# Full-width counting matmuls in the threshold search of an expert-choice kernel

### What does this kernel compute?

```python
# attention: B, H, S, D = 4, 8, 768, 48 ; its output becomes x, 3072 tokens x 384
for t in range(S):
    y[:, :, t] = einsum('bhd,bhde->bhe', rt, state + cur)
    state = wt[:, :, :, None] * state + einsum('bhd,bhe->bhde', kt, vt)
...
# experts: E = 8, cap = 3072 // 8 = 384 tokens each, F = 1024
logits = x @ w_gate
for idx in np.argsort(-logits.flatten()):        # the best (token, expert) pair first
    tok, e = idx // E, idx % E
    if assigned[tok] >= 0 or counts[e] >= cap: continue
    assigned[tok] = e; counts[e] += 1
out[mask_e] = np.maximum(x[mask_e] @ w1[e], 0) @ w2[e]
...
# feed-forward, 384 -> 2048 -> 384
h = x @ w_in
return (h * np.clip(h + 3, 0, 6) / 6) @ w_out
```

### What does the change do?

The stationary operand of `count` becomes 128 columns wide. `choice` is now the front of a wider array `choices`, 24 x 8 columns and 120 columns of zeros behind them, and matmul t takes the 128 columns from 8t on: its own 8, which land in the first 8 partitions of the result as before, and 120 that belong to later tiles or are zero, whose results nobody reads. `full` becomes 128 partitions tall, zero below the first 8, and `find_any` takes all 128 rows of it and of `ones`. VectorE gets two memsets with a `link` each at the start of its experts' block. The number of matmuls, their moving operands and their order are as they were. In the changed kernel the lines lie one to three further down: `count` is L891, `find_any` L897, `product` L926.

```diff
-        choice = sb("choice", TE, BF16)
+        choices = sb("choices", [128, TILES * E + 128 - E], BF16)
+        choice = choices[:, 0:TILES * E].rearrange("p (t e) -> p t e", e=E)
...
-        full = sb("full", [E, J], BF16)
+        full = sb("full", [128, J], BF16)
...
-        counts = [ps[0:E, 5 if r < ROUNDS - 1 else 2, 0:J] for r in range(ROUNDS)]
+        counts = [ps[:, 5 if r < ROUNDS - 1 else 2, 0:J] for r in range(ROUNDS)]
...
+            link(dve.memset(choices[:, TILES * E:], 0.0))
+            link(dve.memset(full[:, :], 0.0))
             link(dve.tensor_reduce(ends[:, 0:1], logits[:, :, :].rearrange("p t e -> p (t e)"), AX.X, ALU.max))
...
-                dve.tensor_scalar(full[:, :], counts[r], needT[0:E, 0:1], None, ALU.is_ge).then_inc(full_ready, 1)
+                dve.tensor_scalar(full[0:E, :], counts[r][0:E, :], needT[0:E, 0:1], None, ALU.is_ge).then_inc(full_ready, 1)
...
-                    last = pe.matmul(counts[r], choice[:, t, :], above[:, t, :], start=(t == 0), stop=(t == TILES - 1))
+                    last = pe.matmul(counts[r], choices[:, t * E:t * E + 128], above[:, t, :], start=(t == 0), stop=(t == TILES - 1))
...
-                pe.matmul(anyone[r], ones[0:E, :], full[:, :], start=True, stop=True).then_inc(any_ready, 1)
+                pe.matmul(anyone[r], ones[:, :], full[:, :], start=True, stop=True).then_inc(any_ready, 1)
```

### What did one profiled run look like?

The page is one execution under the profiler, slowest core; times in us unless marked ns, Lnnn a source line. Parts: engine busy times, 40 slices in busy tenths (PEclk is TensorE's granted clock), DMA queues, the critical chain, the costliest instruction groups (busy, mean ns, idle before and its releaser), DMA issues.

```text
span 928.7 us, 18325 instructions
## 1 busy us (share of the span) xinstructions
PE 840.5 (91%) x6752; PEld 794.9 (86%) x6752; DVE 597.5 (64%) x1111; ACT 353.3 (38%) x765; POOL 267.5 (29%) x311
## 2 busy tenths in 40 slices
PE   5899989721499999999999999999999999999996
PEld 5898888711499999999999999999999999999996
DVE  6778777568667745875675587458656755873210
ACT  3666655511223432342334234333423342344322
POOL 3333323232202420351144024203511440242133
PEclk9999998955599999999999999999999999999998
DMA  6455666222301210130023012101300230121000
GB/s 236 134 187 181 197 190 201 79 68 88 116 1 47 83 60 0 45 116 25 0 85 102 0 45 92 49 0 47 114 25 0 88 99 0 45 93 49 1 1 26
DMA packets 22407, 70.03 MB, mean 75 GB/s; under 512 B 3040, under 2 KB 9312, under 8 KB 22368
## 3 DMA queue, kind: packets, MB, share of 16 engines
q1 hardware_dynamic: 19296, 60.06, 19.8%
q0 software_dynamic: 3072, 9.44, 3.2%
HBM read 60.05 MB, written 9.44 MB: 75 GB/s over the span
## 4 chain that ended last, share of the span: by engine, by line
PE 71%; DVE 5%; issue 2%; POOL 1%; ACT 1%; DMA 0%; POOLq 0%; DVEq 0%; ACTq 0%
PE ps L923 65%; PE ps L888 3%; DVE at_q L684 1%; PE ps L917 1%; PE ps L894 1%; DVE yT_lo L842 0%; PE ps L908 0%; ACT yT_hi L629 0%; DVE low L696 0%; DVE cuts L681 0%; DVE at_q L772 0%; DMA rows<-x_rows,gather_ids 0%; POOL act_lo L583 0%; POOL out L595 0%; PE ps L900 0%
## 5 line engine op out<-in xcount | busy, mean ns | idle before, releaser
L583 POOL TENSOR_TENSOR act_lo<-gate,act_hi 128x384 fp32r<-128x384 f32 x128 | 133.6, 1046 | 431.8 <-ACT act_hi L641 431.7
L636 ACT ACTIVATE gate<-ps,three 128x384 f32<-128x384 f32 x128 | 74.5, 582 | 239.2 <-PE ps L923 238.1
L923 PE MATMUL ps<-yT_hi,w_in_hi 128*128 128x384 f32 x384 | 131.9, 344 | 1.8 <-DVE yT_lo L842 1.8
L923 PE MATMUL ps<-w_out_hi,act_hi 128*128 128x384 f32 x384 | 131.1, 341 | 1.2 <-POOL act_lo L583 1.2
L923 PE MATMUL ps<-w_out_hi,act_lo 128*128 128x384 f32 x384 | 129.4, 337 | 0.0
L923 PE MATMUL ps<-yT_hi,w_in_lo 128*128 128x384 f32 x384 | 129.3, 337 | 0.0
L923 PE MATMUL ps<-yT_lo,w_in_hi 128*128 128x384 f32 x384 | 129.0, 336 | 0.0
L923 PE MATMUL ps<-w_out_lo,act_hi 128*128 128x384 f32 x384 | 128.7, 335 | 0.0
L847 DVE SCALAR_TENSOR_TENSOR gate<-gate,ps 128x384 f32<-128x384 f32 x128 | 70.6, 551 | 85.7 <-ACT gate L636 82.2
L624 ACT ACTIVATE act_hi<-ps 128x384 fp32r<-128x384 f32 x64 | 31.5, 492 | 160.6 <-PE ps L923 158.0
L830 DVE SCALAR_TENSOR_TENSOR act_lo<-ps,act_hi 128x384 fp32r<-128x384 f32 x64 | 35.5, 555 | 77.6 <-ACT act_hi L624 77.6
(11 more groups left out here) (160 smaller groups left out, 1673.9 us busy)
## 6 DMA issues: line engine op xcount, KB each, us to landing
raw<-in_w SPq DMA_DIRECT2D x48, 512.0 KB, 3.4
attn_wrk<-in_wrk SPq DMA_DIRECT2D x24, 770.5 KB, 4.7
attn_v<-in_v SPq DMA_DIRECT2D x24, 192.0 KB, 4.9
x_rows<-attn_x SPq DMA_DIRECT2D x24, 192.0 KB, 4.7
raw<-in_w_in SPq DMA_DIRECT2D x6, 512.0 KB, 4.1
raw<-in_w_out SPq DMA_DIRECT2D x6, 512.0 KB, 3.9
rows<-x_rows,gather_ids POOLq DMA_INDIRECT x24
out<-rows,scatter_ids POOLq DMA_INDIRECT x24
```

The source lines that it names most:

```text
L583: pool.tensor_tensor(act[1][:, (H1 + g) % 3, :], gate[:, g % 2, :], act[0][:, (H1 + g) % 3, :].bitcast(F32), ALU.subtract).then_inc(g_lo, 1)
L636: act_.activation(gate[:, g % 2, :], mid[g % 2], ACT.Relu, bias=three[:, 0:1]).then_inc(gate_relu, 1)
L923: last = pe.matmul(out_, w, d, start=start and n == 0, stop=stop and n == len(passes) - 1)
```

### How long did it take before?

| what | value |
|---|---|
| median of three runs | 920.62 us (919.06 to 925.47) |
| the profiled execution's own time | 930.49 us |
| its span | 928.7 us |
| mean granted clock of TensorE | 0.949 of full speed |
| TensorE matmuls, busy | 840.5 us, 91% of the span |
| TensorE weight loads, busy | 794.9 us, 86% |
| VectorE, ScalarE, GpSimd busy | 64%, 38%, 29% |
| share of TensorE in the chain that ended last | 71%, of it L923 65%, L888 3% |

### Did it help?

New time over old: 0.9889, so faster.

The changed kernel takes 912.73 us (median of 4 runs, 909.33 to 913.42) against 922.31 for the kernel before beside it (919.06 to 925.47): ratio 0.9889, interval 0.9843 to 0.9935. With more runs on another chip (6 of it, 18 of the kernel before) it is 914.36 against 925.96, ratio 0.9881, interval 0.9861 to 0.9900. By that ratio it is **11.0 us less, 9.3 to 12.9**; the two medians themselves differ by 11.6. Forecast were 12.0 less.

The account below looks back on a forecast made before the run. TensorE's stream, 71% of the chain, was taken to bound the kernel. Edges 7.0 + 7.0, less 1.7 for first rounds and 0.3 for memsets, made 12.0 us off 920.62: 908.6 us, range 905 to 919 (8 in 10).

Parts of the forecast that it names:

- Edges of `count` and `find_any`: At entry and exit of both groups, 0.30 us becomes 0.10: 0.20 saved 35 times, 7.0 us for each group.
- The pitch: Matmuls of `count` with full-width weights stay 0.029 us apart, as loads hide behind 64 moving columns; no cost.
- Rival B: In `count`, full weights cost a toll: pitch 0.035 to 0.042; at 0.040 only 4.5 us saved, 916.1 us; chance 0.27.
- C: In `count`, loads stand in the open: pitch 0.054, slower, 926.0 or 929.0 us; chance 0.11, slower loads 0.02 more.
- First round of six turns: In turns 2 to 7 GpSimd holds `full`, so TensorE's savings only lengthen its wait: 6 x 0.29 = 1.7 us back.
- Round 4: The w_out product behind `find_any` has 0.49 us to spare on `act_lo`; it stays covered, by 0.05 us.
- Phase -1 and memsets: Before the turns: phase -1 costs 0, at most 3.0 us; two VectorE memsets before GpSimd's reduction cost 0.3 us.
- Sum: Over the whole kernel: 7.0 + 7.0 - 1.7 - 0.3 = 12.0 us saved.
- The time: Whole kernel: 12.0 us taken from the runs' median of 920.62 gives 908.6 us.
- rival A: Whole kernel as forecast, matmuls of `count` near 0.029 us apart: 10.5 to 14.0 us saved, 906.6 to 910; chance 0.50.

### Why was the prediction right, and where it was not?

- **Edges of `count` and `find_any`**, 0.20 each, 70 times: right as a mechanism and nearly in size. Between the product before and the second one behind, 0.19 and 0.20 were measured; lone matmuls added to the stream cost 0.34 each with 8 rows, where 0.33 was forecast. What was missed is the slower pace of the products behind a full-width group: ten groups should give 2.0 us a turn, the turn lost 1.78. That the 0.10 which stays is a float32r load in the open, as the prediction has it, is argued and not shown; in `transpose_x` such loads and their matmuls stand 0.109 apart, which is near it.
- **The pitch**, taken as 0.029: right, and it decided the case. Rival B asked for 0.040 and C for 0.054. `send_names`, the group nearest in shape, was the right row to go by; the 0.013 that the long products carry isn't a toll on each change of weights. The 96-column kernel shows how near the other side was: at 0.044 nothing of the gain is left. The Trainium skill's figure for pairs of loads and matmuls (TensorE: Matmul & The Clock Gate, Back-to-back issue gap), about 81 ns against 56 at 128 moving columns, gives an estimate of 0.054 at 64, and with it a loss; the changed kernel's 0.029 contradicts that estimate.
- **First round of six turns**, 1.7 us back: this step failed. I read a wait of one execution as the kernel's, with GpSimd as what held VectorE. `full` runs beside the scatters in all twelve other profiles, of either kernel. What made `full` start 1.6 to 1.7 us later there than in the other profile of the same kernel is not known, and neither is GpSimd's part in it; no experiment was made on it, since it didn't come again. The forecast that the idle time there would grow by 0.2 was wrong: it is no longer there.
- **Round 4**: right, no wait for `act_lo`; it is done 0.12 us before the product.
- **Phase -1 and memsets**: not to be told from the scatter. From VectorE's first instruction of the block to the first product, the twelve profiles beside the changed kernel's 65.31 lie between 62.98 and 65.86. Some of that lies in single instructions of VectorE, one of which takes 0.32 us in one round and 2.31 in another (`cuts`, kernel before, at 191.50 and 200.22); why is open.
- **Sum.** Seven turns at 2.0 less 1.7 and 0.3 made 12.0. In fact it is six turns at 1.78 and 1.68 from the first group of the seventh to the end, by the two profiles from one chip (506.35 to 495.68 us and 166.86 to 165.18): 12.3. Two errors, 1.7 one way and 1.6 the other, cancelled: that the sum came out so near is luck. The runs' 11.0 (9.3 to 12.9) agrees.
- **The time**, 908.6, was 4.1 us too low: within 905 to 919, but above the 906 to 910 given to rival A, whose mechanism it is. 1.7 of that is the base: I took 12.0 from a median of three runs, 920.62, which a fourth run made 922.31. The other 2.4 is that these first runs show 9.6 less, where the larger comparison shows 11.0. The profiled execution's 930.49 was no better a base: between 0 and VectorE's start in the experts' block lie 174.5 to 184.3 us in the thirteen profiles, a scatter of attention as large as the effect.

The Trainium skill (TensorEngine Tiling, Key Properties) ascribes a drain to a change of tiling mode. The runs fit that, with 0.20 us a group, though no row shows a drain as such. If that is the cause, they add where the mode changes: 8 and 64 rows or columns pay, 96 and 128 don't.

### What carries over to other kernels?

A small bfloat16 group between full-size float32r products can pay much at its edges, here 0.30 us against 0.03 for a lone matmul and 0.70 for 24: compare the distance from the last big matmul to the second one behind with the group's own pitch, and look for a group of full shape beside it as the yardstick. If the group uses 64 or fewer rows or columns, try padding it, rows to 96 or 128, columns to 128 (with 96 the slower loads took the gain back), and see that its loads still hide behind its moving columns. And take two profiles of the kernel before, and charge to it only a wait that both show.

### What did the hardware show that I had not expected?

- Loading 128 bfloat16 columns kept up with a matmul every 0.029 us; loading 96 allowed one every 0.044 and 64 one every 0.033. Of these three the widest load is the fastest; 8 columns, too, allowed one every 0.029. At the low level of the clock 128 columns stood 0.053 apart as 8 did, and 96 stood 0.080.
- The edge is a step, not a slope: 0.27 us at the entry with 8 and 64 columns or rows, 0.17 to 0.18 with 96 and 128.
- Some products behind a 128 x 128 bfloat16 group stand 0.18 us apart instead of 0.173. Behind `find_any` with 96 rows they don't (0.174 to 0.175, then 0.173), and a turn was 0.08 us shorter than with 128. Why is open.
- In one execution out of thirteen profiled, `full` started 1.85 to 1.93 us behind the end of the first `count` in six turns out of six, against 0.24 in the other profile of the same kernel, with the same instructions and nearly the same timing around it.
